# Attention loop of an attention and two-MoE kernel: six tiles run four times becomes four tiles run six times

**Profile.** How to read it: one execution, slowest core, us unless ns; L and a number is a source line. 1 busy time by engine, 2 the same in 40 slices (tenths; PEclk the granted TensorE clock), 3 DMA queues, 4 the chain that set the end, 5 groups by cost and what they waited for, 6 DMA issues and landing times.

```text
span 460.9 us, 13830 instructions
## 1 busy us (share of the span) xinstructions
PE 396.8 (86%) x6023; PEld 304.2 (66%) x6023; DVE 242.7 (53%) x508; ACT 147.0 (32%) x297; POOL 129.2 (28%) x133
## 2 busy tenths in 40 slices
PE   0877999996438989999999999999999995799972
PEld 0766888885205755897878978789787882325551
DVE  1333888886814123556666566665665635344332
ACT  1010344344503324434433343433434321001232
POOL 3321434450233103133532325323250321300000
PEclk9987999999567999999999999999999998589995
DMA  8954899999985966668769587695934659999988
GB/s 301 416 211 148 294 366 380 359 424 426 414 290 189 310 266 212 216 205 251 271 203 348 191 267 274 203 333 189 297 105 121 249 186 351 402 366 422 409 271 288
DMA packets 30716, 131.65 MB, mean 286 GB/s; under 512 B 4240, under 2 KB 11280, under 8 KB 22224
## 3 DMA queue, kind: packets, MB, share of 16 engines
q1 hardware_dynamic: 23904, 118.31, 69.7%
q0 software_dynamic: 4176, 8.00, 6.2%
q10 hardware_dynamic: 2592, 4.72, 2.7%
HBM read 117.63 MB, written 13.37 MB: 284 GB/s over the span
## 4 chain that ended last, share of the span: by engine, by line
PE 75%; issue 7%; DMA 7%; DVE 5%; POOL 3%; ACT 1%; SPq 0%; POOLq 0%; DVEq 0%; ACTq 0%
PE sbank L1457 11%; PE sbank L1458 10%; PE sbank L1459 10%; PE ybank L1518 5%; PE xbank L1389 5%; PE xbank L1536 4%; PE sbank L1642 3%; PE ybank L1609 3%; PE ybank L1473 3%; PE xbank L1424 3%; PE xbank L1500 3%; DMA xg<-x_rows,token_of_row 3%; DMA units<-in_w2t 2%; PE ybank L1366 2%; PE ybank L1401 2%
## 5 line engine op out<-in xcount | busy, mean ns | idle before, releaser
L1457 PE MATMUL sbank<-xT_hi,w_hi 128*128 128x432 f32 x256 | 97.5, 381 | 1.7 <-DVE xT_lo L1075 1.3
L1458 PE MATMUL sbank<-xT_lo,w_hi 128*128 128x432 f32 x256 | 92.0, 360 | 0.0
L1459 PE MATMUL sbank<-xT_hi,w_lo 128*128 128x432 f32 x256 | 91.7, 358 | 0.0
L784 ACT ACTIVATE hT<-sbank 128x432 f32<-128x432 f32 x64 | 33.9, 529 | 120.7 <-PE sbank L1459 120.7
L656 POOL DMA_INDIRECT slot_logits<-logit_rows,ogit_row_of_quadrant_row x32 | 36.2, 1131 | 108.1 <-DVE logit_rows L1104 100.8
L1080 DVE STREAM_TRANSPOSE h_blocks_turned<-hT 128x448 f32<-128x448 f32 x64 | 39.5, 634 | 51.1 <-ACT hT L784 51.1
L1457 PEld LDWEIGHTS sbank<-xT_hi,w_hi 128*128 128x128 f32 x256 | 48.1, 188 | 15.1 <-issue 11.4
L649 POOL DMA_INDIRECT xg<-x_rows,token_of_row x32 | 34.4, 1075 | 79.5 <-PE ybank L1473 55.1
L1458 PEld LDWEIGHTS sbank<-xT_lo,w_hi 128*128 128x128 f32 x256 | 48.3, 188 | 3.0 <-issue 1.2
L1459 PEld LDWEIGHTS sbank<-xT_hi,w_lo 128*128 128x128 f32 x256 | 48.1, 188 | 2.4
L910 DVE TENSOR_TENSOR w_lo<-w_raw,w_hi 128x1024 fp32r<-128x1024 f32 x32 | 38.7, 1214 | 20.9 <-ACT w_hi L725 20.9
(11 more groups left out here) (163 smaller groups left out, 560.4 us busy)
## 6 DMA issues: line engine op xcount, KB each, us to landing
units<-in_v SPq DMA_DIRECT2D x24, 1024.0 KB, 8.9
qkv<-in_qkv SPq DMA_DIRECT2D x23, 1024.0 KB, 7.7
units<-in_w2t SPq DMA_DIRECT2D x8, 2048.0 KB, 12.1
w_raw<-in_w SPq DMA_DIRECT2D x32, 512.0 KB, 4.0
w<-in_w SPq DMA_DIRECT2D x8, 2048.0 KB, 10.8
out<-orow SPq DMA_DIRECT2D x12, 512.0 KB, 5.1
x_rows<-xraw ACTq DMA_DIRECT2D x18, 256.0 KB, 8.3
units<-in_v SPq DMA_DIRECT2D x8, 512.0 KB, 4.6
```

Source lines behind the costliest of these rows:

```text
L784: act.activation(hT[:, m, 0:TC], bank[OUT[m % 2]][:, 0:TC], ACT.Relu).then_inc(s_hT, 1)
L1457: pe.matmul(out, wh, xh, start=first_, stop=False)
L1458: pe.matmul(out, wh, xl, start=False, stop=False)
L1459: return pe.matmul(out, wl, xh, start=False, stop=last_)
```

**Old kernel.**

| what | us |
|---|---|
| median of three runs | 461.74 |
| profiled execution, its own time | 462.87 |
| its span | 460.9 |
| TensorE busy, share of the span | 396.8, 86% |
| scores of tile 0 start / last scores times v ends | 11.71 / 110.20 |
| one decay of k on GpSimd (24 of them) | 1.047 |
| one decay of a state on GpSimd (20) | 0.617 |
| one sum to a first state half on VectorE | 0.42 |
| gathers of x landed, first turn of them starts | 137.81 |

**Computes.**

```python
def _attn_ref(q, k, v):                      # q, k, v: 4 x 8 heads x 768 x 64, float32
    ...
    for t in range(S):
        state = gamma[None, :, None, None] * state + np.einsum('bhd,bhe->bhde', k[:, :, t], v[:, :, t])
        y[:, :, t] = scale * np.einsum('bhd,bhde->bhe', q[:, :, t], state)

def reference(**kwargs):
    attn_out = _attn_ref(**attn_kwargs)
    x = np.ascontiguousarray(attn_out.transpose(0, 2, 1, 3)).reshape(B * S, H * D)   # 3072 x 512
    x = _moe_ref(x=x, **moe_kwargs)          # top-1 of 8 experts: relu(x w1) w2, gated
    return _moe2_ref(x=x, **moe2_kwargs)     # soft MoE, 32 slots
```

**Change tried.** The loop's body holds four tiles and runs six times. Homes of q, k, v go from six to four, and homes of the first state half from three to four. As four does not divide six, a batch's first tile no longer stands at a fixed place of the body: its first state half is now zeroed by VectorE, and q is multiplied by it as in any other tile. Scores wait for the decayed k in place of the load's own semaphore. The transposed w2 of expert 0 is issued ahead of the last load of q, k, v, and two experts' homes are exchanged.

```diff
-NB, NX = CH, 12
+NB, NX = 4, 12
...
-        st_a = [put(f"state_first{i}", [PAIRS, HD], at=a) for i in range(3)]
+        st_a = [put(f"state_first{i}", [PAIRS, HD], at=a) for i in range(NB)]
...
-        WT_AT = [in_unit(n) for n in (2, 3, 5, 4, 6, 7, 3, 5)]
+        WT_AT = [in_unit(n) for n in (2, 3, 7, 4, 6, 5, 3, 7)]
...
             for i in range(NB, T):
+                if i == T - 1:
+                    load_wT(0)
                 load_in(i)
-            load_wT(0)
             load_w1(0, 0)
             load_wT(1)
...
             def state_first(i):
                 if i % CH > 0:
...
+                else:
+                    dve.memset(st_a[i % NB][:, :, :], 0.0).then_inc(s_Sa, 1)
...
-            def scores(i, c, bt):
-                pe.wait_ge(s_in[c], 16 * (bt + 1))
+            def scores(i, c):
+                pe.wait_ge(s_kd, i + 1)
                 pe.wait_ge(s_Sb, i + 1)
-                if c + 1 < CH:
-                    pe.wait_ge(s_Sa, bt * (CH - 1) + c + 1)
+                pe.wait_ge(s_Sa, i + 2)
...
-                for x in range(1 if c == 0 else 0, 2):
-                    st = (st_a[c % 3], st_b[c % 2])[x]
+                for x in range(2):
+                    st = (st_a[c], st_b[c % 2])[x]
...
-            with pe.Fori(0, BATCH) as bt:
-                for c in range(CH):
-                    i = bt * CH + c
-                    scores(i, c, bt)
-                    kv_product(i + 1, (c + 1) % CH)
+            pe.wait_ge(s_in[0], 16)
+            with pe.Fori(0, T // NB) as it:
+                for c in range(NB):
+                    i = it * NB + c
+                    scores(i, c)
+                    kv_product(i + 1, (c + 1) % NB)
                     q_times_state(i, c)
-                    x_gates(i - 1, (c - 1) % CH)
+                    x_gates(i - 1, (c - 1) % NB)
                     scores_times_v(i, c)
```

More of the change, by code:

```diff
@@ L916, in state_second @@
                 if i % CH > 0:
-                    dve.wait_ge(s_Sa, i // CH * (CH - 1) + i % CH)
-                    dve.tensor_tensor(st_b[i % 2][:, :, :], own, st_a[i % 3][:, :, :], ALU.add).then_inc(s_Sb, 1)
+                    dve.wait_ge(s_Sa, i + 1)
+                    dve.tensor_tensor(st_b[i % 2][:, :, :], own, st_a[i % NB][:, :, :], ALU.add).then_inc(s_Sb, 1)
                 else:
@@ L924, in state_first @@
                     dve.wait_ge(s_sd, i // CH * (CH - 1) + i % CH)
-                    dve.tensor_tensor(st_a[i % 3][:, :, :], sbank[:, 1, KV_AT].rearrange("p (a e) -> p a e", e=HD), sdec[:, :, :],
+                    dve.tensor_tensor(st_a[i % NB][:, :, :], sbank[:, 1, KV_AT].rearrange("p (a e) -> p a e", e=HD), sdec[:, :, :],
                                       ALU.add).then_inc(s_Sa, 1)
+                else:
+                    dve.memset(st_a[i % NB][:, :, :], 0.0).then_inc(s_Sa, 1)
             def masked(i):
@@ L997, in _ @@
             dve.sem_inc(s_y, 1)
+            state_first(0)
             state_second(0)
@@ L1010, in _ @@
                     pick(r_, (i - 1) % ROUND)
+                if i == T - 2:
+                    dve.sem_inc(s_Sa, 1)
             y_keep(T - 1)
@@ L1401, in scores_times_v @@
                             mm = pe.matmul(y_at(a_, n, x), kv[c][x_, 1, hd * HD:(hd + 1) * HD], am[c % 2][x_, n * PAIRS + a_, :],
-                                           start=(c == 0 and x == 0 and a_ < 2), stop=True, skip_group_check=True)
+                                           start=False, stop=True, skip_group_check=True)
                 mm.then_inc(s_av, 1)
@@ L1407, in _ @@
             pe.wait_ge(s_z, 1)
-            with pe.Fori(0, BATCH) as bt:
-                for c in range(CH):
-                    i = bt * CH + c
-                    scores(i, c, bt)
-                    kv_product(i + 1, (c + 1) % CH)
+            pe.wait_ge(s_in[0], 16)
[4 more added lines that the diff above has]
+                    kv_product(i + 1, (c + 1) % NB)
                     q_times_state(i, c)
-                    x_gates(i - 1, (c - 1) % CH)
+                    x_gates(i - 1, (c - 1) % NB)
                     scores_times_v(i, c)
-            x_gates(T - 1, CH - 1)
+            x_gates(T - 1, NB - 1)
             def w2_parts(g_, half, ks):
```

**Effect.** New time over old: 1.0185, so slower.

The changed kernel takes 470.08 us (median of four runs, 469.16 to 472.85), against 461.93 us for the kernel before beside it. The ratio is 1.0185 with a 95% interval of 1.0128 to 1.0243: it is slower by about 8 us. The profiled execution took 470.96 us, its span is 469.1 us, 8.2 us more than before.

A forecast was written before the change was run, and what follows sets the result against it. It took the loop as bound by a cold first pass, then by TensorE 97% busy with DMA engines at a share of 0.99. Terms: -7 + 6 + 1 + 1 + 1 = about +2 us, so 463.5 us, range 455 to 470.

The forecast's parts named there:

- The gain of the cold tiles: Loop's first pass: two cold tiles and the second dry stretch go, about 6 us; first shortens 1 to 2; 7 us gained.
- The step that failed: Loads in the loop: with fewer transfers queued a landing takes 5.7 us, so 3.8 us a tile, 6 us lost.
- The prediction's ring: Loop: end of tile i to scores of tile i+3 must fit a landing and 2.3 us; three tiles take 11.5 us.
- the products with zeroed halves: Products in the loop with the zeroed first state halves: under 1 us cost in all, entered as +1.
- the wait behind w2: Loop's last tiles: w2 issued ahead of the last load stalls them by about 1 us.
- The 2.3 us: Ring apart from the landing: 1.05 and 0.62 us on GpSimd, 0.42 on VectorE, about 0.2 of signals.
- The prediction's own remark: Loads in the loop: if landings stay at 7.7 us, the kernel would take over 470 us.
- The 1 us more of waiting for the gathers: Behind the loop: other weights start only when tile 19 is done, not 17, leaving perhaps 1 us more for the gathers.

**Why the prediction was wrong.**

**The main cause.** The loop became bound by its loads. With four homes a load starts only when the tile four places earlier ends, and GpSimd, which decays k and the state in one stream, has to wait for that landing before it can decay the state that the next scores need. GpSimd waited 38.2 us for landings between 46 and 110 us (1.5 before), and the 18 tiles from tile 6 on took 82.9 us instead of 62.9, with TensorE idle for 14.0 of the 20 us. The depth is what costs: the old kernel with nothing changed but loads four tiles ahead instead of six took 470.92 us, the same as the change (470.08), beside 460.98 for the old kernel. And it costs through the landing in front of GpSimd: the changed kernel with k's rows, which GpSimd alone reads, in four homes of their own that come free as soon as GpSimd has decayed them, at the same bytes, took 458.91 us, 0.9932 (0.9888 to 0.9976) of the kernel before.

**The gain of the cold tiles**, the slow first pass of the loop whose last two tiles the shorter body drops, had been put at 7 us. It was 9.1: tile 6 started at 38.21 instead of 47.27. Of that, 5.8 came with the shallower start alone (41.47 in the old body with loads four ahead), so two thirds of the gain were not the shorter body but the 2 MB that no longer stood in the queues while TensorE ran dry. One of the profile's two queues of instructions shows 31 packets and 0.51 MB over the whole execution before, 29 and 0.48 after, some 16 KB each. Before the change, six of them lie in the first 46 us and none from 46 to 110; after it, four and none. The Trainium skill, "Runtime: NRT & Kernel Launch", section "Instruction fetch mechanics", says that a sequencer fetches code in blocks of 16 KiB through a DMA queue of its own; the packet size agrees, and the shorter dry stretches with less data queued fit it, though no run here isolated the fetch.

**The step that failed** is the sentence that a landing would take an estimated 5.7 us "with fewer transfers queued", so 3.8 us a tile and 6 us lost over 18 tiles. Landings from 46 to 110 us were 7.6 us (median), no shorter than the 7.7 of before. The prediction's ring holds a landing, 2.3 us of decays, sum and signals, and a tile of 3.5 us, for every three tiles; with 7.6 it gives (7.6 + 2.3 + 3.5) / 3 = 4.5 us a tile, and 4.6 were measured. So 20 us were lost over the 18 tiles, where the prediction had 6, and 2 more for the products with zeroed halves and the wait behind w2, which the 20 hold too. The 2.3 us were right (2.2 in the trace, from the start of a decay to the scores), and the ring held to about 0.3 us a tile elsewhere: 3.8 worked out and 4.1 measured in the old body with loads four ahead (landing 5.7), 4.7 and 4.4 in the change with w2 put back (8.3). The forecast of 463.5 us was 6.6 us too low, and 470.08 lies just past the end of its range, 455 to 470; the larger gain at the start and the 3 us that came back behind the loop kept it that near. The zeroed halves were not measured alone.

The prediction left the stores of x, 256 KB a tile from ScalarE's queue, out of the landing. The trace of before had both sizes: loads issued from 30 to 46 us, ahead of the first store of x at 51.83, landed in 5.2 us (median), those issued from 46 to 110 us in 7.7. In the changed kernel it was 4.7 and 7.6, and with its stores in the loop thinned to an eighth, 4.8 from 46 to 110 us. The stores are not the whole of it, since with all of them the old body with loads four ahead had 5.7; why that is shorter stays open. Nor was the prediction's figure enough where it did come true: in that kernel a tile took 4.1 us, not 3.8, and 10.4 us were lost over the 18 tiles, not 6. The prediction's own remark, that over 470 us would follow if landings stayed at 7.7, was the case that came in the change; it should have been the likeliest one.

The Trainium skill, "DMA: Bandwidth & Descriptors", section "Queues, rings and completion order", says that a DMA engine serves the queues that have work in turn, packet by packet. The traces agree in direction: 4.7 us without stores beside the loads, 7.6 with them.

**The transposed w2 ahead of the last load of q, k, v** had been put at 1 us, and the other weights, which start later, at another. In the loop the order cost more: TensorE waited 4.28 us for the last load, and its granted clock, 1.00 during that wait, was 0.52 from 114 to 117 us, behind it; with w2 put back the loop ended 4.3 us earlier. But the kernel then took 470.42 us, no different from 470.08, since the gathers behind the loop came 1.5 us later instead. The 1 us more of waiting for the gathers came out otherwise in each kernel, as the next part shows.

**Why the end does not follow the loop's end.** The loop ended 11.0 us later; the first turn of gathered rows, TensorE's first work on the x that is gathered by expert behind the loop, came 7.8 us later; and the span grew by 8.2. In the change the gathers were issued 15.8 us behind the loop's end, as before, and the first then landed in 8.6 us instead of 11.8: that is where 3 us came back. In the old body with loads four ahead, and in the change with w2 put back, the gathers waited for the last stores of x instead, which landed at 132.5 and 135.5 (124.3 before), and the first turn came 1.6 and 2.6 us later than the loop's end alone would tell. The table has the megabytes moved up to 110 us, worked out from the rates of the windows 0 to 46 and 46 to 110 us, and the times of the profiled execution of each kernel, one of several runs:

| kernel | MB moved by 110 us | loop ends | gathers issued | first turn | time of this execution |
|---|---|---|---|---|---|
| before | 36.0 | 110.1 | 126.0 | 137.8 | 462.9 |
| the change | 33.4 | 121.1 | 136.9 | 145.6 | 471.0 |
| old body, loads four ahead | 32.8 | 114.7 | 133.8 | 144.1 | 468.5 |
| the change, w2 put back | 31.8 | 116.8 | 136.8 | 147.1 | 472.8 |
| the change, k's rows apart | 38.0 | 106.9 | 122.8 | 131.5 | 458.3 |

The time less the first turn is 324.4 to 326.8 us in all five; less the loop's end it is 349.9 to 356.0. One reading is that the gathers share the DMA engines with the weights queued behind the loads, so that their rows come when the bytes ahead of them have been moved. At 379 GB/s, the rate from 110 to 138 us after the change, the 2.6 MB that it is behind are 7.0 us of transfers, and the first turn came 7.8 us later; for the others the same sum gives 8.4, 11.1 and -5.3 us, and 6.3, 9.3 and -6.3 were measured. By that reading a loop that starves the DMA engines pays even for waits that TensorE could have hidden. It gives the direction in all of them and the size to about 2 us; no run tested it by itself.

**What to carry to other kernels.**

Before homes are given up for shorter code, write down the ring that a home closes: landing, every instruction between the landing and the work that frees the home, and the work itself, divided by the tiles that it spans. Take the landing from the stretch in question, with all other queues at work (7.7 us here), not from one in which they rest (5.2), and work out the time for both before a figure between them is chosen. If the ring is too long, try to take out of it the part of a load that the in-order engine needs, as k's rows here (458.9 us instead of 470.1), before adding depth for everything.

**What the runs showed of the hardware that was not expected.**

TensorE's granted clock fell behind waits in the loop that had not been there before. Timeline of TensorE after the change; the second row is the next turn of a tile, whose eight products take 1.25 us where the granted clock is 1.00 (2.4 GHz) and 2.20 here, where it is 0.52 (1.2 GHz) from 114 to 117 us:

```profile
112.46 0.69 PE L1360 MATMUL sbank<-qkv 64*64 64x64 f32 x32 [4.28 <-DVE state_first L926]
...
114.88 2.20 PE L1394 MATMUL xbank<-ident_and_gates,xT 128*128 128x144 f32 x8
```

TensorE had been idle for 4.28 us ahead of the first row, at a granted clock of 1.00 from 108 to 112 us; from 117 to 121 us it was 1.00 again.

And moving fewer bytes a second did not by itself make a landing shorter: with 322 GB/s from 46 to 110 us, not 369, a load still took 7.6 us, as with 7.7 before.
